# Attention's last product in one pass of 128 by 192 columns, its four blocks summed on VectorE and GpSimd

### What is the reference?

```python
for c in range(S // 32):                      # chunks of 32 queries
    q_c = q[:, :, 32*c : 32*c + 32]
    k_full = concat([mem_k, k[:, :, max(0, 32*c - 16) : 32*c + 40]])
    v_full = concat([mem_v, v[:, :, max(0, 32*c - 16) : 32*c + 40]])
    s = (1 / sqrt(D)) * q_c @ k_full.T
    a = exp(s - max(s)); a = a / (sum(a) + 1e-9)
    out[:, :, chunk] = a @ v_full
x = out as (3072, 512)
h = x @ w_in;  x = (max(h, 0) + alpha * min(h, 0)) @ w_out        # first layer
h = x @ w_in2; y = (h * sigmoid(1.702 * h)) @ w_out2              # second layer
```

### What was edited?

- High and low part of a window's probabilities lie side by side (`pt`, 192 columns), those of its values too (`v_split`, 128 columns). Per window one matmul of 128 by 192 columns takes the place of three of 64 by 96. Its result holds four blocks: rows 0 to 63 the high values by either part of the probabilities, rows 64 to 127 the low values by them.
- VectorE sums the first two blocks in pairs from PSUM into `x_raw` (a reduce of 64 x 384 x 2), ScalarE copies the third into the new `x_rest` where it copied the head before, and GpSimd adds `x_rest` to `x_raw` once for every two heads. The fourth block is not used.
- The result takes two banks, `p_turn` and `p_score`: `values` also waits until the next head's scores have been masked, and `score` and `turn` wait until the results of earlier heads have been summed and copied.
- `turn` moves from step s + 4 to s + 3, `values` from the end of step s + 6 into the middle of step s + 5, between the matmuls of an `up` or `down`.
- On ScalarE a step's exponentials stand ahead of its copy of the head and its split of the hidden layer, behind them before.

```diff
@@ -82,7 +82,8 @@
 SCORES_AT = [2, 5, 8, 11, 14, 17, 20, 23]
-TURN_LAG, VALUE_LAG = 4, 6
+TURN_LAG, VALUE_LAG = 3, 5
+HALF = NW // 2
 LAST_UP = STEPS.index(("up", FB - 1))
...
@@ -157,13 +158,11 @@
         k_lo = at("k_lo", place["qk_hi"], [P, 2, NW * WK], F32R)
-        v_hi = at("v_hi", place["k_lo"], [P, VRING, NW * D], F32R)
-        v_lo = at("v_lo", place["v_hi"], [P, VRING, NW * D], F32R)
-        score_rows = at("score_rows", place["v_lo"], [P, NW, WK])
+        v_split = at("v_split", place["k_lo"], [P, VRING, NW, 2, D], F32R)
+        score_rows = at("score_rows", place["v_split"], [P, NW, WK])
         prob_rows = at("prob_rows", place["score_rows"], [P, NW, WK])
-        pt_hi_first = at("pt_hi", place["prob_rows"], [P, TOK], F32R)
-        pt_lo_first = at("pt_lo", place["pt_hi"], [P, TOK], F32R)
-        mask = at("mask", place["pt_lo"], [WQ, NW + 1, WK], mybir.dt.bfloat16)
+        pt = at("pt", place["prob_rows"], [P, NW, 2, WQ], F32R)
+        mask = at("mask", place["pt"], [WQ, NW + 1, WK], mybir.dt.bfloat16)
         ident = at("ident", place["mask"], [WQ, WQ])
...
@@ -201,13 +200,14 @@
         down_ring = at("down_ring", place["up_ring"], [P, DOWN_RING, 2, 2, 2 * P], F32R)
+        x_rest = at("x_rest", place["row_inv"], [P, TOK])
         assert place["x_mix"] <= place["qkv_other"]
...
         p_y = [ps(f"p_y{i}") for i in range(KC)]
-        p_score = ps("p_score")
-        p_turn = ps("p_turn")
+        p_pair = ctx.enter_context(nc.psum_tensor("p_pair", [P, 2 * 512], F32))
+        p_turn, p_score = p_pair[:, 0:512], p_pair[:, 512:1024]
         up_bank = [[p_score, p_turn], p_h]
...
@@ -215,7 +215,8 @@
         scores, probs = score_rows[0:WQ], prob_rows[0:WQ]
-        pt_hi, pt_lo = pt_hi_first[:, :], pt_lo_first[:, :]
+        products_of = p_pair[:, :].rearrange("p (b n) -> p b n", b=2)[:, :, 0:HALF * 2 * WQ].rearrange(
+            "p b (w a q) -> p b w a q", w=HALF, a=2)
         score_bank, turn_bank = [p_score, p_y[0]], [p_turn, p_y[1]]
...
@@ -462,11 +468,18 @@
         def _(pool):
+            def add_rest(g, h):
+
+                pool.wait_ge(head_summed, g - HEADS + 1)
+                pool.wait_ge(rest_copied, g - HEADS + 1)
+                x = x_raw[:, h // 2, :]
+                pool.tensor_tensor(x, x, x_rest[:, :], ALU.add).then_inc(head_taken, 2)
+
             def split_kv(g, h, raw):
...
                 pool.tensor_tensor(k_lo[:, h % 2, :], raw[:, KO:VO], qk_hi[:, h % 2, KO:VO], ALU.subtract)
-                pool.tensor_tensor(v_lo[:, h % VRING, :], raw[:, VO:QKV], v_hi[:, h % VRING, :],
-                                   ALU.subtract).then_inc(kv_lo_done, 1)
+                pool.tensor_tensor(v_split[:, h % VRING, :, 1, :], raw[:, VO:QKV].rearrange("p (w d) -> p w d", w=NW),
+                                   v_split[:, h % VRING, :, 0, :], ALU.subtract).then_inc(kv_lo_done, 1)
...
@@ -531,6 +544,10 @@
+                    if attention:
+                        for h in after(k, VALUE_LAG + 1):
+                            if h % 2:
+                                add_rest(HEADS * t + HEADS + h, h)
                     if pending is not None and not first:
...
@@ -592,7 +609,8 @@
                 act.activation(qk_hi[:, h % 2, :], raw[:, 0:VO], ACT.Copy)
-                act.activation(v_hi[:, h % VRING, :], raw[:, VO:QKV], ACT.Copy).then_inc(qkv_hi_done, 1)
+                act.activation(v_split[:, h % VRING, :, 0, :], raw[:, VO:QKV].rearrange("p (w d) -> p w d", w=NW),
+                               ACT.Copy).then_inc(qkv_hi_done, 1)
...
@@ -610,7 +628,8 @@
                 act.wait_ge(turned, g + 1)
-                act.activation(pt_hi, p_turn[:, 0:TOK], ACT.Copy).then_inc(pt_hi_done, 1)
+                act.activation(pt[:, :, 0, :], p_turn[:, 0:TOK].rearrange("p (w q) -> p w q", w=NW),
+                               ACT.Copy).then_inc(pt_hi_done, 1)
...
@@ -624,12 +643,12 @@
-            def take_head(g, h, t):
+            def copy_rest(g, h):
                 act.wait_ge(head_ready, g + 1)
-                act.wait_ge(x_lo_done, KC * t)
+                act.wait_ge(head_taken, g - h % 2)
                 part = D * (h % 2)
-                act.activation(x_raw[part:part + D, h // 2, :], p_turn[0:D, 0:TOK],
-                               ACT.Copy).then_inc(head_taken, 1)
+                act.activation(x_rest[part:part + D, :].rearrange("p (b w q) -> p b w q", b=2, w=HALF),
+                               products_of[D:P, :, :, 0, :], ACT.Copy).then_inc(rest_copied, 1)
...
@@ -720,8 +739,10 @@
                             split_turned(g0 + h)
+                        for h in exps_at(k, first):
+                            exponentials(g0 + h, probs, scores)
                         for h in after(k, VALUE_LAG):
-                            take_head(g0 + h, h, t + 1)
+                            copy_rest(g0 + h, h)
                     for b in range(FB):
...
@@ -730,8 +751,6 @@
                     if attention:
-                        for h in after(k, 1):
-                            exponentials(g0 + h, probs, scores)
                         for h in splits(k):
...
@@ -879,7 +898,16 @@
                 dve.wait_ge(pt_hi_done, g + 1)
-                dve.tensor_tensor(pt_lo, p_turn[:, 0:TOK], pt_hi, ALU.subtract).then_inc(pt_lo_done, 1)
+                dve.tensor_tensor(pt[:, :, 1, :], p_turn[:, 0:TOK].rearrange("p (w q) -> p w q", w=NW), pt[:, :, 0, :],
+                                  ALU.subtract).then_inc(pt_lo_done, 1)
+
+            def sum_head(g, h, t):
+                dve.wait_ge(head_ready, g + 1)
+                dve.wait_ge(x_lo_done, KC * t)
+                part = D * (h % 2)
+                dve.tensor_reduce(x_raw[part:part + D, h // 2, :].rearrange("p (b w q) -> p b w q", b=2, w=HALF),
+                                  products_of[0:D].rearrange("p b w a q -> p b w q a"), AX.X,
+                                  ALU.add).then_inc(head_summed, 1)
...
@@ -953,6 +981,8 @@
                     if attention:
+                        for h in after(k, VALUE_LAG):
+                            sum_head(g0 + h, h, t + 1)
                         for h in after(k, 2):
...
@@ -1156,6 +1186,10 @@
                 pe.wait_ge(masked, g)
+                summed = g - HEADS if h == 0 else g - HEADS - 1
+                if summed > 0:
+                    pe.wait_ge(head_summed, summed)
+                    pe.wait_ge(rest_copied, summed)
                 for w in range(NW):
...
@@ -1174,7 +1208,11 @@
                 pe.wait_ge(probs_ready, g + 1)
-                pe.wait_ge(head_taken, g)
+                if g > HEADS:
+                    pe.wait_ge(head_summed, g - HEADS)
+                    pe.wait_ge(rest_copied, g - HEADS)
+                else:
+                    pe.wait_ge(head_taken, g)
                 for w in range(NW):
...
@@ -1189,17 +1227,14 @@
                 pe.wait_ge(pt_lo_done, g + 1)
+                pe.wait_ge(masked, g + 2 if h < HEADS - 1 else g + 1)
                 for w in range(NW):
-                    vh = v_hi[:, h % VRING, w * D:(w + 1) * D]
-                    vl = v_lo[:, h % VRING, w * D:(w + 1) * D]
-                    cols = slice(w * WQ, (w + 1) * WQ)
-                    o = p_turn[0:D, cols]
-                    pe.matmul(o, vh, pt_hi[:, cols], start=True, stop=False)
-                    pe.matmul(o, vh, pt_lo[:, cols], start=False, stop=False)
-                    last = pe.matmul(o, vl, pt_hi[:, cols], start=False, stop=True)
+                    o = [p_turn, p_score][w // HALF][:, w % HALF * 2 * WQ:(w % HALF + 1) * 2 * WQ]
+                    last = pe.matmul(o, v_split[:, h % VRING, w].rearrange("p a d -> p (a d)"),
+                                     pt[:, w].rearrange("p a q -> p (a q)"), start=True, stop=True)
                 last.then_inc(head_ready, 1)
-            def up(t, f, first=False, chunks=range(KC)):
+            def up(t, f, first=False, chunks=range(KC), between=()):
...
@@ -1208,6 +1243,8 @@
                 for c in chunks:
+                    for g, h in between if c == KC // 2 else ():
+                        values(g, h)
                     if f == 0:
...
@@ -1306,15 +1345,14 @@
                 for k, (kind, f) in enumerate(FIRST_STEPS if first else STEPS):
+                    heads = [(g0 + h, h) for h in after(k, VALUE_LAG)] if attention else []
                     if kind == "up":
-                        up(t, f, first, [KC - 1] if first and f < AHEAD else range(KC))
+                        up(t, f, first, [KC - 1] if first and f < AHEAD else range(KC), heads)
                     else:
-                        down_first(t, f, first)
+                        down_first(t, f, first, heads)
                     if attention:
...
                             turn(g0 + h)
-                        for h in after(k, VALUE_LAG):
-                            values(g0 + h, h)
                         for h in first_scores(k) if first else after(k, 0):
```

(9 more changed lines are left out.)

### What does the profiler show before the change?

The page is one execution under the profiler, slowest core; times in us unless marked ns, Lnnn a source line. Parts: engine busy times, 40 slices in busy tenths (PEclk is TensorE's granted clock), DMA queues, the critical chain, the costliest instruction groups (busy, mean ns, idle before and its releaser), DMA issues.

```text
span 1136.6 us, 18841 instructions
## 1 busy us (share of the span) xinstructions
PE 1121.4 (99%) x6615; PEld 1031.2 (91%) x6615; DVE 817.5 (72%) x1188; ACT 556.1 (49%) x1210; POOL 544.1 (48%) x435
## 2 busy tenths in 40 slices
PE   8899999999999999999999999999999999999997
PEld 7799999999999999999999998888888888888886
DVE  7787676676775775865764526569877788797678
ACT  7664565565564655554653325424434354245330
POOL 5793563654663654654644414336323354334234
PEclk9899999999999999999999999999999999999999
DMA  9341343553444444532426027666688666667455
GB/s 280 128 158 43 125 159 126 174 167 136 165 165 161 169 161 143 168 128 89 146 86 249 2 67 270 192 196 193 188 278 260 199 187 199 189 221 241 151 165 167
DMA packets 84878, 190.11 MB, mean 167 GB/s; under 512 B 5952, under 2 KB 11072, under 8 KB 84800
## 3 DMA queue, kind: packets, MB, share of 16 engines
q1 hardware_dynamic: 67648, 151.29, 42.0%
q10 hardware_dynamic: 17152, 37.75, 9.6%
HBM read 147.07 MB, written 41.94 MB: 166 GB/s over the span
## 4 chain that ended last, share of the span: by engine, by line
PE 94%; DVE 2%; ACT 1%; issue 1%; DMA 0%; POOL 0%; POOLq 0%; SPq 0%; DVEq 0%
PE p_y L1236 8%; PE p_y L1238 8%; PE p_y L1237 8%; PE p_h L1218 8%; PE p_h L1220 8%; PE p_h L1219 8%; PE p_y L1248 6%; PE p_y L1246 6%; PE p_y L1247 6%; PE p_h L1248 3%; PE p_h L1246 3%; PE p_h L1247 3%; PE p_score L1162 2%; PE p_turn L1179 2%; PE p_score L1248 2%; PE p_turn L1248 2%
## 5 line engine op out<-in xcount | busy, mean ns | idle before, releaser
L559 POOL TENSOR_TENSOR gs_lo<-hidden,gs_hi 128x1024 fp32r<-128x1024 f32 x60 | 154.5, 2579 | 273.8 <-ACT gs_hi L774 273.8
L480 POOL TENSOR_TENSOR g_lo<-g_raw,g_hi 128x384 fp32r<-128x384 f32 x112 | 122.5, 1094 | 224.6 <-ACT g_hi L648 224.5
L1236 PE MATMUL p_y<-g_hi,w_hi 128*128 128x384 f32 x512 | 177.0, 346 | 0.1
L1218 PE MATMUL p_h<-x_hi,w_hi 128*128 128x384 f32 x504 | 172.6, 342 | 0.0
L1238 PE MATMUL p_y<-g_hi,w_lo 128*128 128x384 f32 x512 | 172.1, 336 | 0.0
L1237 PE MATMUL p_y<-g_lo,w_hi 128*128 128x384 f32 x512 | 172.0, 336 | 0.0
L1220 PE MATMUL p_h<-x_hi,w_lo 128*128 128x384 f32 x504 | 168.7, 335 | 0.0
L1219 PE MATMUL p_h<-x_lo,w_hi 128*128 128x384 f32 x504 | 168.6, 334 | 0.0
L648 ACT ACTIVATE g_hi<-g_raw 128x384 fp32r<-128x384 f32 x128 | 67.2, 525 | 182.1 <-DVE g_raw L903 181.5
L901 DVE TENSOR_SCALAR g_raw<-p_h,alpha_sb 128x384 f32<-128x384 f32 x126 | 77.3, 613 | 76.9 <-PE p_h L1220 76.1
L1246 PE MATMUL p_y<-gs_hi,down_ring 128*128 128x512 f32 x336 | 130.9, 390 | 1.0 <-DVE rest L1022 1.0
(11 more groups left out here) (167 smaller groups left out, 2661.2 us busy)
## 6 DMA issues: line engine op xcount, KB each, us to landing
up_ring<-pairs SPq DMA_DIRECT2D x84, 512.0 KB, 3.7
down_ring<-pairs SPq DMA_DIRECT2D x84, 512.0 KB, 3.7
pairs<-pair_split ACTq DMA_DIRECT2D x16, 1024.0 KB, 5.0
qkv_raw<-qkv SPq DMA_DIRECT2D x28, 576.0 KB, 3.9
qkv_other<-qkv SPq DMA_DIRECT2D x28, 576.0 KB, 3.7
pairs<-pair_split ACTq DMA_DIRECT2D x16, 768.0 KB, 3.8
w_ring<-weights SPq DMA_DIRECT2D x16, 512.0 KB, 5.4
w_raw<-halves ACTq DMA_DIRECT2D x16, 512.0 KB, 5.7
```

Source lines behind the costliest of these rows:

```text
L480: pool.tensor_tensor(g_lo[:, f % GRING, :], g_raw[:, f % 2, :], g_hi[:, f % GRING, :], ALU.subtract).then_inc(g_lo_done, 1)
L559: pool.tensor_tensor(gs_lo[:, j], source, gs_hi[:, j], ALU.subtract).then_inc(gs_lo_pool, 1)
L1218: pe.matmul(o, w_hi[:, f, cols], x_hi[:, c, :], start=(c == 0), stop=False)
L1236: pe.matmul(o, w_hi[:, f, cols], g_hi[:, s, :], start=(f == 0), stop=False)
```

### What were the times without the change?

| | |
|---|---|
| median of 3 runs | 1140.45 us (1139.42 to 1140.91) |
| profiled execution, its own time | 1138.24 us |
| its span in the profile | 1136.6 us |
| busy: TensorE matmuls / weight loads | 1121.4 us (99%) / 1031.2 us (91%) |
| busy: VectorE / ScalarE / GpSimd | 817.5 us (72%) / 556.1 us (49%) / 544.1 us (48%) |
| chain that ended last | TensorE 94%, VectorE 2%, ScalarE 1%, issue 1% |

### What did the forecast say?

TensorE was taken to bound the kernel, busy throughout a tile of 81.00 us: 1140.5 less 12.5 us saved on value matmuls plus 2 us of waits gives 1130 us, range 1126.5 to 1138.

### What happened to the run time?

Change in run time: +0.62%.

The changed kernel is slower: 1147.18 and 1146.85 us against 1139.93 us before (median of 4), a ratio of 1.0062 (95% interval 1.0045 to 1.0079). Two further executions took 2832 and 3910 us, for a reason that no trace shows, and are left out here and in the ratio. The profiled execution took 1147.18 us; its span is 1145.2 us, 8.6 us longer than that of before.

The account below looks back on a forecast made before the run.

Parts of the forecast that it names:

- What TensorE saves: Value matmuls on TensorE: four wide ones at 0.47 us replace twelve at 0.69, saving 0.22 us a head, 12.5 us over 56.
- the forecast's slope: TensorE's weight load: matmul pitch grows from 0.057 us at 64 columns to 0.087 at 96, so about 0.117 at 128.
- The price of the pair sum: VectorE's added sum of 768 elements a row: about 1.0 us a head, 8 us a tile.
- the slack: Before the turn: probabilities come 5.9 us after a head's scores, TensorE asks about 6.7 us after them, so it hardly waits.
- the earlier exponentials: ScalarE's exponentials put first in a step: win 0.9 us, about what the pair sum ahead of the division costs.
- such waits in all: TensorE waiting where a weight split also sits on VectorE and the margin may run out: 2 us in total.
- The rival that was named: Division late for every turn: 0.4 us of waiting a head, 22 us less 12.5 saved, 1150 us; chance of slower 0.09.

### Why was the prediction wrong?

The main cause of the loss: VectorE, which works its list in order, became the engine that TensorE waits for. The pair sum of 0.95 us a head stands in that list ahead of the division, and the same change asks for the divided probabilities one step earlier. TensorE saved 0.25 us a head, 13.9 us in all, and waited 21 us more before it could turn probabilities (24.0 us, by the starts of its matmuls, against 3.0 before), which leaves the 7 us by which the kernel became slower. With the pair sum cut to a quarter and the turn put back, both in the changed kernel, the time was 1127.16 us, 0.9894 of the time before, and the waits of the steady tiles (those behind tile 0, the first) were gone.

**What TensorE saves was right.** Forecast was 0.22 us a head, 12.5 us in all (0.22 times 56 is 12.3), from the pitch of weight loads. Four matmuls of 128 by 192 take 0.43 us where twelve of 64 by 96 took 0.69, and in the kernel with the pair sum cut and the turn put back, whose steady tiles have no waits, a tile of eight heads is 1.98 us shorter, 0.25 us a head. The pitches of 0.057, 0.087 and 0.107 us for weights of 64, 96 and 128 columns are 0.84 to 0.91 ns a column of the weights and 0.56 to 0.68 ns a column of the 96, 128 and 192 streamed, so they follow the weights more closely; the forecast's slope, 0.117 us for 128 columns, was a little steep. The Trainium skill, "TensorE: Matmul & The Clock Gate", section "LDWEIGHTS (loading the stationary operand)", gives the load's time in nanoseconds as about the weights' columns divided by 1.2, which makes 53, 80 and 107 as an estimate. The pitches of these traces lie within 10% of it.

**The price of the pair sum was right too**: 0.95 us against a forecast of about 1.0.

**The step that failed is the slack.** The prediction took one head of the kernel before, 5.9 us from its scores to its probabilities, against 6.7 us until the turn, and held that the earlier exponentials (0.9 us won) would pay for the sum (0.9 us lost); 2 us were set aside for "such waits in all", and 21 us came. That head was among the quickest: in each steady tile of the kernel before, the eight heads took 5.5 to 7.8 us from the end of their scores to their probabilities, and four of them more than 6.7 us, without any sum. At the fullest step of a steady tile of the changed kernel TensorE did ask 6.8 us after the scores, but the probabilities came after 8.3 us. The exponentials were early, and it helped nothing there: the division began 3.4 us after they were done, since VectorE had 1.15 us of query split, 1.66 us of weight split and 0.94 us of sum before it. What counted here is not how long the inputs take but when VectorE's list came to the division, in the step where the list is longest.

**The rival that was named came in its outcome, and only in part in its mechanism**: a division late for every turn behind a sum that must wait for the middle of a step, at 0.4 us of waiting a head. Measured were 21 us in 56 heads, 0.38 us a head, and 1147 us where it said 1150. But only three turns of eight wait in a steady tile (1.6, 0.5 and 0.5 us), and there the sum did not wait for TensorE's step: VectorE came to it late, straight from its operation before. That the mean fits so closely is in part luck. The chance of a slower kernel was put at less than one in ten.

**The sum is the largest part, and no single edit brings the loss back.** The changed kernel took 1.0062 of the time before. A pair sum cut to a quarter alone takes 0.9% of the time before off that (about 10 us), the turn put back alone 0.6%, GpSimd's sum cut to 32 columns alone 0.5%, short sum and later turn together 1.7%. With the turn put back, shortening the sum still gives 1.1%. The earlier turn in the kernel before, without any sum, costs only 0.3%. With the turn put back and the whole sum kept, the waits left the turns and appeared before the values (7.9 us), which were asked for sooner behind the turn; with the same order of steps and the short sum they were gone from the steady tiles. So VectorE's load is the cause, and the turn the place where it shows first.

**Tile 0 takes the largest part, 5.3 of 8.6 us.** TensorE reaches its first turn a step sooner and waits 5.3 us instead of 2.9 for probabilities that come at the same time as before (50.1 us against 49.8). Most later turns there wait 0.1 to 1.7 us, VectorE being busy for 5.3 to 5.9 of every 6 us between 58 and 100 us. Behind the wait of 1.7 us, in which TensorE worked 0.13 of 1.6 us, its granted clock fell from 2.4 to 1.2 GHz for 3.4 us, which it did not do at this place before; a wait of 2.1 us in the kernel with the short sum alone was followed by no such fall. Over tile 0 TensorE was idle for 8.4 us instead of 3.2, and busy for 83.1 us against 83.0 although the product saves some 2 us a tile: the second stretch at half clock, which costs about half of its 3.4 us by an estimate, took most of that back. With the short sum alone and with GpSimd's sum cut alone tile 0 became 2.0 and 2.3 us shorter; TensorE was idle there for as long (8.8 and 8.4 us), but the second stretch at half clock was missing. Stretches of the changed kernel (PE, PEld, DVE, ACT, POOL, clock, DMA):

```profile
94.00:95.60 1.60, 0.13 (x1) 0.00 (x0) 1.50 (x5) 0.00 (x0) 1.60 (x3) 1.00 0.52 104
...
97.00:99.00 2.00, 2.00 (x8) 2.00 (x8) 1.93 (x5) 1.20 (x2) 0.23 (x1) 0.50 0.00 0
99.00:101.00 2.00, 2.00 (x10) 2.00 (x9) 1.97 (x3) 1.89 (x9) 1.46 (x1) 0.68 0.00 0
```

Left open: with the short sum and the later turn tile 0 still took 86.57 us, some 2 us above what the product's saving would leave (86.23 less 2.0), 1.3 us of it perhaps the clearing of `x_raw` that the short sum needs on VectorE, which is not shown. A kernel that keeps the whole sum and loses the waits was not tried, nor the new product with both lags as before (turn at step s + 4, values at s + 6).

### What carries over to other kernels?

Work moved from a saturated engine to one that is 70% busy is free only if it stands behind nothing that the saturated engine waits for: read the in-order list of the receiving engine over a whole period, at its fullest step, and add the new operation there. When the same change also shortens the lead of the consumer, the two eat the same slack; test them apart and together. A wait that disappears from one line may show up at the next line that the same engine feeds.

### What did the runs show of the hardware?

VectorE's operations with two operands in SBUF mostly took longer when they began while a GpSimd operation was running. The main operation of the division (96 x 512) took 0.96 to 1.45 us in each of the 32 cases of the changed kernel where one was running at its start, and 0.69 us in each of the other 27, in 7 of which a GpSimd operation began beside it. The split of the queries for heads of odd number (`qkv_other`) costs 0.69 us on average in the kernel before and 1.17 us in the changed kernel (before, then changed; all 28, busy us and mean ns):

```profile
L855 DVE TENSOR_TENSOR qk_hi<-qkv_other,qk_hi 64x384 fp32r<-64x384 f32 x28 | 19.3, 690 | 3.6 <-ACT v_hi L595 2.9
```

```profile
L874 DVE TENSOR_TENSOR qk_hi<-qkv_other,qk_hi 64x384 fp32r<-64x384 f32 x28 | 32.7, 1167 | 3.6 <-ACT v_split L612 2.9
```

It was 1.17 us with the earlier turn alone and with GpSimd's sum cut short, and 0.73 us with the turn put back: the new order of steps, not GpSimd's new work, makes it longer, and that alone gives VectorE 13 us more to do. In both kernels all 28 lie beside some GpSimd work, so what counts is the moment: in the changed kernel the 18 that began during a GpSimd operation took 0.87 to 1.68 us, and the 10 beside which one began later 0.56 us. The pair sum, which reads PSUM, took 0.94 to 0.95 us in all 56 cases. The Trainium skill, "SBUF — State Buffer", section "SBUF: two separate sides", says that a VectorE operation with two inputs in SBUF and a GpSimd operation that reads SBUF can't use their shared pair of ports together: whichever starts first has it for its whole instruction. The division that began during GpSimd's sum and ended 0.55 us after it agrees with that, and so do the 0.56 and 0.69 us of the operations that began first.
